# Combinations one or two a slot over 17 slots, and finer waits at the border of two kernel parts

## The chip, the cores and the metric

The kernel runs on one core of a Trainium2 chip. Its time is the device time of one execution in microseconds (us). The times in the profile come from one further execution that was traced. The engines are called PE (TensorE, matmuls), DVE (VectorE), ACT (ScalarE), POOL (GpSimd) and SP (SyncE, which here only issues DMAs). Each works through its own instruction list in order and waits on semaphores that other engines raise.

## The reference

Three layers run one after the other on 3072 tokens of 384 features. First a gated linear recurrence (4 batches, 8 heads, 768 steps, head size 48):

```python
state = alpha[t][:, None] * state + outer(k[t], v[t])
y[t]  = q[t] @ state
```

Its result, with heads joined, is `x` (3072 x 384). Then a mixture in which all four experts are computed (width 1024 each), and a block with a gated activation (width 2048):

```python
p = domain_probs / (domain_probs.sum(-1) + 1e-9)
out = sum(p[:, e:e+1] * (relu(x @ w1[e]) @ w2[e]) for e in range(4))
h = out @ w_in
result = (h * clip(h + 3, 0, 6) / 6) @ w_out
```

## The kernel before, in words

Tokens lie in six tiles of 512 columns. Every matmul is done in three passes on rounded operands: `hi` is a value rounded by ACT, `lo` is the rest, computed by DVE or POOL, and hi x hi, hi x lo and lo x hi are added up in PSUM.

**First part, slots 0 to 143.** It does the recurrence for all tiles and the two feed-forward layers for the first three tiles. A slot is one weight block of 128 hidden features. In slot g PE does `hidden(g)` (9 matmuls into one of two banks) and `project(g - 2)` (9 matmuls into three output banks 3, 4 and 5). Slots 128 to 143 are the last phase, the second layer of the third tile. There ACT does `gate_hidden` (a relu), DVE the gate's product, ACT `hidden_hi`, DVE `hidden_lo(g)`; `hidden(g + 2)` waits for the latter. ACT and POOL also round the weights of slot g + 3 (`weights_hi`, `weights_lo`). When a phase ends, `collect` copies the three output banks to `result` (1/6 scaled), and SP stores them; the first `project` of the next phase waits for each bank.

**Second part, 24 groups of two weight blocks.** The other three tiles are done with fewer products: 15 named products (P2, P4, P0, P14 and so on, in the order of `PRODUCTS`) of combinations of x tiles (`b_hi`, `b_lo`) with combinations of weights (`wform`, split into `w1_hi`, `w1_lo`). DVE's eight `mix` operations and ACT's `keep_sum` copies join products into six blocks in six banks; later products wait for mixes. `finish_block` (DVE), `block_hi` (ACT) and `block_lo` (POOL) prepare the six blocks of hidden features, and nine `unit` steps of 6 matmuls each multiply them by the second weights; DVE's `accumulate` drains each unit from one of two banks. Groups 0 to 15 are the experts, 16 to 23 the second layer. Within a group the order of PE is `COURSE`: products of group q beside units of group q - 1. Groups 0 and 16 differ. In group 0 there are no units, and the last two `project` calls of the first part stand behind P0 and P9. For group 16 all nine units of group 15 come first, since its x is their result.

**The combinations.** For group 0 and again for group 16, 14 `combine` steps on DVE (`tensor_tensor` of two 128x512 tiles in SBUF), 15 roundings on ACT (`combined_hi`) and 15 low parts (six on DVE, nine on POOL for group 0) prepare the x side. For group 0 they are written by hand into the slots from `BUILD_FROM` on: one list per engine, indexed by g - `BUILD_FROM`; DVE does the slot's part after its gate product and before `hidden_lo(g)`. For group 16 they are placed behind the accumulates of group 15.

**The weights of the second part.** POOL computes the forms of group q (`forms`, nine operations), ACT rounds them (`forms_hi`, parts 0 and 1), POOL computes their rest (`forms_lo`, parts 0 and 1: the first part has the unchanged blocks and forms 0 to 4, the second forms 5 to 10). `second_hi` and `second_lo` do the same for the second weights of the group.

In the list of POOL a group is `second_lo`, `forms_lo(q + 1, 0)`, `block_lo(q, 0)`, `forms_lo(q + 1, 1)`, `block_lo(q, 1)` to `block_lo(q, 4)`, `forms(q + 2)`. The lines of the profile: L853 `hidden`, L872 `project`, L899 `product`, L919 `unit`, L1141 `hidden_lo`, L1161 `collect`, L1190 `combine`, L1198 and L1834 `combined_lo` on DVE and POOL, L1257 `mix`, L1269 `finish_block`, L1288 `accumulate`, L1777 `weights_lo`, L1817 and L1821 the last pieces of the two parts of `forms_lo`, L1842 `block_lo`.

Of the kernel before, what the change touches and what calls it, by code (L numbers as in the profile page):

```python
# [138 lines left out]
BUILD_FROM = SLOTS - 16  # L139
# [123 lines left out]
def build(nc, qa, kk, v, dp, w, diag, level, ident, prob_scratch, out):  # L263
    TOK = TILES * TILE

    with ExitStack() as ctx:
# [280 lines left out]
        def _(sp):  # L547
# [33 lines left out]
            def store(t, k):  # L581

                sp.wait_ge(out_free, K3 * PHASES.index(("M", t)) + k + 1)
                sp.dma_start(out[:, k, t * TILE:(t + 1) * TILE], result[:, k, :]).then_inc(stored, 16)
# [53 lines left out]
            for g in range(SLOTS):  # L638
                if EARLY <= g + LOAD_AHEAD < SLOTS + RAW:
                    load_w(g + LOAD_AHEAD)  # L640
                if g in SCORE_AT and SCORE_AT[g] + QRING < CHUNKS:
                    load_qk(SCORE_AT[g] + QRING)
                if g in STATE_AT and STATE_AT[g] + 2 < CHUNKS:
                    load_v(STATE_AT[g] + 2)
                if g in PROBS_AT:
                    load_probs(*PROBS_AT[g])
                for t in range(FIRST - 1):
                    if g == M_START[t] + M_SLOTS + BEHIND:
                        for k in range(K3):
                            store(t, k)  # L650
            load_probs_late(0)
            for k in range(K3):
                store(FIRST - 1, k)
# [9 lines left out]
        def _(pe):  # L663
# [212 lines left out]
            def product(q, name):  # L876
# [3 lines left out]
                if i == 0:  # L880
                    pe.wait_ge(w1_hi_made, HI_STEPS * (q + 1))
                    pe.wait_ge(w1_lo_made, HI_STEPS * (q + 1))
# [94 lines left out]
        def _(dve):  # L977
# [185 lines left out]

            def normalise(step):
# [36 lines left out]
            def combinations(g, part):  # L1201
# [11 lines left out]
                if part == 0:  # L1213
# [4 lines left out]
                    combine(g, 1, held(g, "P2"), x(0, 1), x(1, 2), ALU.subtract)  # L1218
                    combined_lo(g, "P4")
                elif part == 1:  # L1220
                    x_ready(4)
                    combine(g, 2, x(0, 2), x(0, 2), x(2, 2), ALU.add)
                    combined_lo(g, "P0")
                    combined_lo(g, "P2")
                    combine(g, 3, held(g, "P14"), x(0, 2), x(0, 1), ALU.subtract)
                elif part == 2:
                    combined_lo(g, "P13")
                    combined_lo(g, "P11")
                    combine(g, 4, x(2, 2), x(1, 2), x(2, 2), ALU.subtract, over="P11")
                    combined_lo(g, "P14")  # L1230
                elif part == 3:
                    x_ready(6)
                    combine(g, 5, x(1, 2), x(1, 1), x(1, 2), ALU.subtract, over="P0")
                elif part == 4:
                    combined_lo(g, "P3")
                    combine(g, 6, x(0, 0), x(0, 0), x(0, 2), ALU.subtract, over="P3")
                elif part == 5:
                    combined_lo(g, "P7")
                elif part == 6:
                    x_ready(9)  # L1240
                    combine(g, 7, x(2, 0), x(2, 0), x(1, 0), ALU.add, over="P7")
                    combine(g, 8, x(0, 2), x(2, 0), x(1, 1), ALU.subtract)
                elif part == 7:
                    combine(g, 9, x(1, 0), x(1, 1), x(1, 0), ALU.subtract)
                    combine(g, 10, x(1, 0), x(1, 0), x(0, 0), ALU.add)
                else:
                    combine(g, 11, x(2, 2), x(2, 2), x(0, 0), ALU.subtract)
                    combine(g, 12, x(2, 1), x(2, 1), x(0, 1), ALU.add, over="P13")
                    combine(g, 13, x(2, 1), x(2, 1), x(0, 2), ALU.subtract)
# [98 lines left out]
            for g in range(SLOTS):  # L1348
# [28 lines left out]
                if g >= BUILD_FROM:  # L1377
                    for part in ((0,), (), (1,), (), (2,), (3,), (4,), (5,), (6,), (), (7,), (8,), (), (), (), ())[
                            g - BUILD_FROM]:
                        combinations(0, part)  # L1380
            hidden_lo(SLOTS - 1)
            for q in range(GROUPS + 1):
                beside = 0 < q < GROUPS and q != GROUPS_E
                if q == GROUPS_E or q == GROUPS:
                    for n in range(NU):
                        accumulate(q - 1, n)
                        if q == GROUPS_E and n >= 2:
                            combinations(q, n - 2)
                if q < GROUPS:
# [6 lines left out]
                    if q == GROUPS_E:  # L1396
                        combinations(q, 7)
                        combinations(q, 8)
# [3 lines left out]
                    if q == 0:  # L1402
                        collect(len(PHASES) - 1)
# [3 lines left out]
                    if q == 0:  # L1407
                        dve.wait_ge(out_free, K3 * len(PHASES))
                    mix(q, 5, 10, 4, sums[3], sums[1], stage(q, 1), ALU.add)
                    finish_block(q, 1)  # L1410
                    if beside:
# [16 lines left out]
        def _(act):  # L1428
# [201 lines left out]
            for g in range(SLOTS):  # L1630
# [22 lines left out]
                if g >= BUILD_FROM:  # L1653
                    for name in (("P4", "P0", "P2"), (), ("P13", "P11", "P14"), ("P3",), ("P7",), ("P1",), ("P8",), (),
                                 ("P5", "P12"), (), ("P9",), ("P6", "P10"), (), (), (), ())[g - BUILD_FROM]:
# [5 lines left out]
            for q in range(GROUPS):  # L1661
# [12 lines left out]
                elif q == 0:  # L1674
                    keep_sum(q, 0)
                    keep_sum(q, 1)
                else:
# [8 lines left out]
                if of_experts(q):  # L1686
                    keep_sum(q, 3)
                    if q == 0:
                        second_hi(q)
                        forms_hi(q + 1, 0)  # L1690
                        forms_hi(q + 1, 1)
# [18 lines left out]
        def _(pool):  # L1710
# [149 lines left out]
            for g in range(SLOTS):  # L1860
# [12 lines left out]
                if g >= BUILD_FROM:  # L1873
                    for name in ((), ("P2",), (), ("P11",), (), (), ("P1",), ("P8",), (), ("P5",), ("P12",), ("P9",), ("P6",), ("P10",), (),
                                 ())[
                            g - BUILD_FROM]:
                        combined_lo(0, name)
            forms(1)
            for q in range(GROUPS):
                if q:  # L1880
                    block_lo(q - 1, NB - 1)
                second_lo(q)
# [7 lines left out]
                else:  # L1890
                    if q + 1 < GROUPS:
                        forms_lo(q + 1, 0)
                    block_lo(q, 0)
                    if q + 1 < GROUPS:
# [73 lines left out]
```

## Time and profile before

| | us |
|---|---|
| median of 3 runs | 1350.63 (1350.01 to 1351.38) |
| profiled execution, its own time | 1352.57 |
| span of the profiled execution, first to last instruction | 1350.7 |
| PE busy | 1306.0 (97%) |
| POOL busy | 1015.1 (75%) |
| DVE busy | 945.2 (70%) |
| ACT busy | 612.8 (45%) |

The span is a little shorter than the profiled execution's time, which also holds what lies before the first and after the last instruction. The mean granted clock of PE is 0.99 of its full speed. In a timeline a row gives the start and the length of an instruction or a run of equal ones; a bracket gives the idle time of the engine before it and what ended it. PE's matmuls overlap: each is shown with about 0.39 us and the next starts 0.23 us after it. Times are counted from the start of the span.

### The profile page before, as it was taken

The page shows a single profiled execution, that of the slowest core. Times are in us where ns is not written, and L with a number is a line of the kernel's source. Part 1 is how long each engine was busy: PE and PEld are TensorE (multiplying, and loading weights), DVE is VectorE, ACT ScalarE, POOL GpSimd, SP SyncE. Part 2 cuts the span into 40 slices and gives each one's busy share as a digit, 9 for nine tenths or more (in the row PEclk, how much of TensorE's full clock was granted, in tenths as well). Part 3 has the DMA queues.
Part 4 walks back from the last instruction along what each step waited for, and adds up shares of the span by engine and source line. Part 5 has one row for each costly group of instructions (what it writes and reads, how often), then busy time and mean ns, then how long its engine had stood idle before and what let it go on. Part 6 is the DMA issues. An engine that isn't in the chain of part 4 may idle for free.

```text
span 1350.7 us, 33125 instructions
## 1 busy us (share of the span) xinstructions
PE 1306.0 (97%) x12146; PEld 1057.2 (78%) x12146; DVE 945.2 (70%) x1842; ACT 612.8 (45%) x1335; POOL 1015.1 (75%) x1356
## 2 busy tenths in 40 slices
PE   8899999999999999999999989999999997699999
PEld 6687887887888878887877768888888886488887
DVE  6967778777777777777756566767676766666665
ACT  5644334433455534445555444343434343455542
POOL 7976766777777777777646888787878786788872
PEclk8999999999999999999999989999999999899999
DMA  5343333333334343433223220111101010010101
GB/s 163 97 147 109 121 120 120 119 122 113 116 101 132 114 151 103 130 104 101 90 83 117 71 71 31 64 36 35 61 35 62 32 41 31 0 48 24 48 1 71
DMA packets 61070, 112.57 MB, mean 83 GB/s; under 512 B 7152, under 2 KB 31984, under 8 KB 60912
## 3 DMA queue, kind: packets, MB, share of 16 engines
q1 hardware_dynamic: 60912, 110.45, 25.8%
q8 instruction: 100, 1.64, 0.5%
q14 instruction: 58, 0.48, 0.1%
HBM read 105.66 MB, written 4.77 MB: 82 GB/s over the span
## 4 chain that ended last, share of the span: by engine, by line
PE 88%; POOL 2%; DVE 2%; issue 1%; ACT 1%; DVEq 0%; ACTq 0%; POOLq 0%
PE psum L872 22%; PE psum L853 21%; PE psum L919 21%; PE psum L899 17%; PE psum L718 2%; PE psum L710 1%; POOL h_lo L1842 1%; PE psum L784 1%; PE psum L764 1%; PE psum L754 1%; PE psum L799 1%; DVE acc L1190 1%; PE psum L701 1%; DVE acc L1288 0%; POOL w_lo L1821 0%
## 5 line engine op out<-in xcount | busy, mean ns | idle before, releaser
L1777 POOL TENSOR_TENSOR w_lo<-w_raw,w_hi 128x384 fp32r<-128x384 f32 x288 | 290.9, 1031 | 173.2 <-ACT w_hi L1525 172.9
L1842 POOL TENSOR_TENSOR h_lo<-g,h_hi 128x512 fp32r<-128x512 f32 x144 | 185.0, 1292 | 91.3 <-ACT h_hi L1602 91.2
L1518 ACT ACTIVATE h_hi<-psum 128x512 fp32r<-128x512 f32 (+1 forms) x144 | 84.8, 589 | 313.8 <-DVE psum L1123 255.9
L1602 ACT ACTIVATE h_hi<-g 128x512 fp32r<-128x512 f32 x144 | 90.6, 634 | 233.6 <-PE psum L919 126.8
L919 PE MATMUL psum<-h_hi,w_hi 128*128 128x512 f32 x432 | 170.0, 393 | 12.8 <-POOL h_lo L1842 6.7
L872 PE MATMUL psum<-h_hi,w_hi 128*128 128x512 f32 x423 | 173.4, 410 | 0.3 <-DVE result L1161 0.3
L853 PE MATMUL psum<-x_hi,w_hi 128*128 128x512 f32 (+1 forms) x432 | 166.7, 386 | 4.1 <-issue 3.4
L919 PE MATMUL psum<-h_hi,w_lo 128*128 128x512 f32 x432 | 169.9, 393 | 0.0
L919 PE MATMUL psum<-h_lo,w_hi 128*128 128x512 f32 x432 | 169.7, 393 | 0.0
L853 PE MATMUL psum<-x_lo,w_hi 128*128 128x512 f32 (+1 forms) x432 | 166.2, 385 | 0.0
L853 PE MATMUL psum<-x_hi,w_lo 128*128 128x512 f32 (+1 forms) x432 | 166.1, 384 | 0.0
L872 PE MATMUL psum<-h_hi,w_lo 128*128 128x512 f32 x423 | 165.6, 391 | 0.0
L872 PE MATMUL psum<-h_lo,w_hi 128*128 128x512 f32 x423 | 164.9, 390 | 0.0
L899 PE MATMUL psum<-b_hi,w_hi 128*128 128x512 f32 x360 | 143.4, 398 | 12.4 <-DVE psum L1257 7.1
L899 PE MATMUL psum<-b_hi,w_lo 128*128 128x512 f32 x360 | 142.3, 395 | 0.0
L899 PE MATMUL psum<-b_lo,w_hi 128*128 128x512 f32 x360 | 141.9, 394 | 0.0
L1288 DVE TENSOR_TENSOR acc<-psum,acc 128x512 f32<-128x512 f32 x135 | 93.2, 690 | 53.8 <-PE psum L919 52.8
L1525 ACT ACTIVATE w_hi<-w_raw 128x768 fp32r<-128x768 f32 x144 | 120.5, 837 | 0.1
L1123 DVE SCALAR_TENSOR_TENSOR psum<-psum,probs 128x512 f32<-128x512 f32 x88 | 61.1, 694 | 75.1 <-PE psum L853 75.1
L1257 DVE TENSOR_TENSOR psum<-psum,xa 128x512 f32<-128x512 f32 x102 | 69.6, 698 | 57.9 <-ACT xa L1578 31.1
L919 PEld LDWEIGHTS psum<-h_hi,w_hi 128*128 128x128 f32 x432 | 81.7, 189 | 32.9 <-DVE acc L1288 9.1
L1045 DVE COPY_PREDICATED p_kept<-level_sb,psum 128x128 f32<-128x128 int32 x304 | 98.2, 323 | 8.3
(151 smaller groups left out, 2910.8 us busy)
## 6 DMA issues: line engine op xcount, KB each, us to landing
w_raw<-w SPq DMA_DIRECT2D x192, 384.0 KB, 3.1
alpha_q<-qa SPq DMA_DIRECT2D x48, 256.0 KB, 3.7
k_raw<-kk SPq DMA_DIRECT2D x48, 128.0 KB, 3.4
v_sb<-v SPq DMA_DIRECT2D x48, 96.0 KB, 2.9
probs<-prob_scratch SPq DMA_DIRECT2D x12, 256.0 KB, 3.8
probs<-prob_scratch SPq DMA_DIRECT2D x4, 768.0 KB, 4.1
out<-result SPq DMA_DIRECT2D x9, 256.0 KB, 3.8
out<-xa SPq DMA_DIRECT2D x9, 256.0 KB, 2.0
```

The source lines that it names most:

```text
L853: mm = pe.matmul(h_bank[g % 2][:, cols], a, x[:, cols], start=k == 0 and i == 0, stop=k == K3 - 1 and i == 2)
L872: mm = pe.matmul(out_bank[k], a, x, start=first and i == 0, stop=(last or g == PLAIN - 1) and i == 2, skip_group_check=ph == 0)
L899: mm = pe.matmul(sums[to], a, x, start=i < len(FREED_BY) and step == 0, stop=step == 2, skip_group_check=True)
L919: mm = pe.matmul(unit_bank[at % 2], a, x, start=f == 0 and step == 0, stop=f == 1 and step == 2, skip_group_check=True)
L1045: dve.copy_predicated(dst.rearrange("p a (m r x) -> p a m r x", r=2, x=x)[:, :, :, 1, :], mask.to_broadcast([P, 4, m, x]), s[:, :, at:at + ...
L1257: dve.tensor_tensor(out, psum_sum, other, op).then_inc(mix_made, 1)
L1288: op = dve.tensor_tensor(acc[:, t, k, :], s, acc[:, t, k, :], ALU.add)
L1518: act.activation(h_at(h_hi, x_hi, g)[:, cols], h_bank[g % 2][:, cols], ACT.Relu if g < PLAIN else ACT.Copy).then_inc(hh_made, 1)
L1525: act.activation(w_hi[:, g % RING, :], w_raw[:, g % RAW, :], ACT.Copy).then_inc(w_hi_made, 1)
L1602: act.activation(h2_hi[:, b % H_RING, :], g32[:, b % G_RING, :], ACT.Copy).then_inc(block_hi_made, 1)
L1777: op = pool.tensor_tensor(w_lo[:, g % RING, cols], w_raw[:, g % RAW, cols], w_hi[:, g % RING, cols].bitcast(F32), ALU.subtract)
L1842: pool.tensor_tensor(h2_lo[:, b % H_RING, :], g32[:, b % G_RING, :], hi, ALU.subtract).then_inc(block_lo_made, 1)
```

## The change

The combinations of group 0 start one slot earlier (slot 127) and their parts are cut finer: twelve parts on DVE, at most two operations of DVE a slot, with the roundings on ACT and the low parts on POOL moved to the matching slots. The same twelve parts are used for group 16, placed behind other accumulates. P2 and P4 wait for the first three of four steps of the low weights only, and P0 for all. At the end of the first part `mix` 4 goes ahead of the last collect; the bank that mix 5 writes is copied first, and the other two are copied behind the second `finish_block`; the last stores follow that order. ACT rounds the forms of group 1 between its copies in group 0 instead of behind `second_hi`, and POOL does both parts of `forms_lo` of group 1 ahead of `second_lo`.

```diff
@@ -136,7 +136,7 @@
...
 KEEP_FROM = FIRST * PER_TILE
-BUILD_FROM = SLOTS - 16
+BUILD_FROM = SLOTS - 17
 H_RING = 9
@@ -578,9 +578,9 @@
...
-            def store(t, k):
-                sp.wait_ge(out_free, K3 * PHASES.index(("M", t)) + k + 1)
+            def store(t, k, i):
+                sp.wait_ge(out_free, K3 * PHASES.index(("M", t)) + i + 1)
                 sp.dma_start(out[:, k, t * TILE:(t + 1) * TILE], result[:, k, :]).then_inc(stored, 16)
@@ -647,10 +647,10 @@
...
                         for k in range(K3):
-                            store(t, k)
+                            store(t, k, k)
             load_probs_late(0)
-            for k in range(K3):
-                store(FIRST - 1, k)
+            for i, k in enumerate((K3 - 1, *range(K3 - 1))):
+                store(FIRST - 1, k, i)
             for g in range(2, GROUPS):
@@ -879,6 +879,8 @@
...
                     pe.wait_ge(w1_hi_made, HI_STEPS * (q + 1))
+                    pe.wait_ge(w1_lo_made, HI_STEPS * q + 3)
+                if i == 2:
                     pe.wait_ge(w1_lo_made, HI_STEPS * (q + 1))
@@ -1161,6 +1163,13 @@
...
+            def collect_last(banks=(K3 - 1,)):
+                dve.wait_ge(out_made, SLOTS)
+                dve.wait_ge(stored, 16 * K3 * (FIRST - 1))
+                for k in banks:
+                    dve.tensor_scalar(result[:, k, :], out_bank[k], 1.0 / 6.0, None, ALU.mult).then_inc(out_free, 1)
@@ -1216,35 +1225,38 @@
                     if of_experts(g):
                         dve.wait_ge(b_hi_made, 1)
                     combine(g, 1, held(g, "P2"), x(0, 1), x(1, 2), ALU.subtract)
+                elif part == 1:
                     combined_lo(g, "P4")
-                elif part == 1:
                     x_ready(4)
                     combine(g, 2, x(0, 2), x(0, 2), x(2, 2), ALU.add)
+                elif part == 2:
                     combined_lo(g, "P0")
                     combined_lo(g, "P2")
                     combine(g, 3, held(g, "P14"), x(0, 2), x(0, 1), ALU.subtract)
-                elif part == 2:
+                elif part == 3:
                     combined_lo(g, "P13")
                     combined_lo(g, "P11")
+                elif part == 4:
                     combine(g, 4, x(2, 2), x(1, 2), x(2, 2), ALU.subtract, over="P11")
                     combined_lo(g, "P14")
-                elif part == 3:
+                elif part == 5:
                     x_ready(6)
                     combine(g, 5, x(1, 2), x(1, 1), x(1, 2), ALU.subtract, over="P0")
-                elif part == 4:
                     combined_lo(g, "P3")
+                elif part == 6:
                     combine(g, 6, x(0, 0), x(0, 0), x(0, 2), ALU.subtract, over="P3")
-                elif part == 5:
                     combined_lo(g, "P7")
-                elif part == 6:
+                elif part == 7:
                     x_ready(9)
                     combine(g, 7, x(2, 0), x(2, 0), x(1, 0), ALU.add, over="P7")
+                elif part == 8:
                     combine(g, 8, x(0, 2), x(2, 0), x(1, 1), ALU.subtract)
-                elif part == 7:
+                elif part == 9:
                     combine(g, 9, x(1, 0), x(1, 1), x(1, 0), ALU.subtract)
                     combine(g, 10, x(1, 0), x(1, 0), x(0, 0), ALU.add)
-                else:
+                elif part == 10:
                     combine(g, 11, x(2, 2), x(2, 2), x(0, 0), ALU.subtract)
+                else:
                     combine(g, 12, x(2, 1), x(2, 1), x(0, 1), ALU.add, over="P13")
                     combine(g, 13, x(2, 1), x(2, 1), x(0, 2), ALU.subtract)
 
@@ -1375,17 +1387,17 @@
...
                 if g >= BUILD_FROM:
-                    for part in ((0,), (), (1,), (), (2,), (3,), (4,), (5,), (6,), (), (7,), (8,), (), (), (), ())[
-                            g - BUILD_FROM]:
-                        combinations(0, part)
+                    if g - BUILD_FROM < 12:
+                        combinations(0, g - BUILD_FROM)
             hidden_lo(SLOTS - 1)
...
                         accumulate(q - 1, n)
-                        if q == GROUPS_E and n >= 2:
-                            combinations(q, n - 2)
+                        if q == GROUPS_E:
+                            for part in ((), (), (0,), (1, 2), (3, 4), (), (5,), (6,), (7, 8))[n]:
+                                combinations(q, part)
                 if q < GROUPS:
@@ -1394,20 +1406,21 @@
...
                     if q == GROUPS_E:
-                        combinations(q, 7)
-                        combinations(q, 8)
+                        for part in (9, 10, 11):
+                            combinations(q, part)
                     mix(q, 2, 6, 2, sums[5], sums[5], stage(q, 1), ALU.add)
...
                     finish_block(q, 0)
-                    if q == 0:
-                        collect(len(PHASES) - 1)
                     if beside:
...
                     if q == 0:
-                        dve.wait_ge(out_free, K3 * len(PHASES))
+                        collect_last()
+                        dve.wait_ge(out_free, K3 * len(PHASES) - 2)
                     mix(q, 5, 10, 4, sums[3], sums[1], stage(q, 1), ALU.add)
                     finish_block(q, 1)
+                    if q == 0:
+                        collect_last(range(K3 - 1))
                     if beside:
@@ -1651,8 +1664,8 @@
...
                 if g >= BUILD_FROM:
-                    for name in (("P4", "P0", "P2"), (), ("P13", "P11", "P14"), ("P3",), ("P7",), ("P1",), ("P8",), (),
-                                 ("P5", "P12"), (), ("P9",), ("P6", "P10"), (), (), (), ())[g - BUILD_FROM]:
+                    for name in (("P4", "P0", "P2"), ("P13",), ("P11", "P14"), ("P3",), ("P7",), ("P1",), ("P8",), ("P5",),
+                                 ("P12",), ("P9",), ("P6",), ("P10",), (), (), (), (), ())[g - BUILD_FROM]:
                         combined_hi(0, name)
@@ -1674,6 +1687,8 @@
...
                     keep_sum(q, 1)
+                    act.wait_ge(h_made, made(SLOTS - 1))
+                    forms_hi(q + 1, 0)
                 else:
@@ -1686,9 +1701,8 @@
...
                     if q == 0:
+                        forms_hi(q + 1, 1)
                         second_hi(q)
-                        forms_hi(q + 1, 0)
-                        forms_hi(q + 1, 1)
                     for j in range(NB - 1):
@@ -1871,14 +1885,16 @@
...
                 if g >= BUILD_FROM:
-                    for name in ((), ("P2",), (), ("P11",), (), (), ("P1",), ("P8",), (), ("P5",), ("P12",), ("P9",), ("P6",), ("P10",), (),
-                                 ())[
-                            g - BUILD_FROM]:
+                    for name in (("P2",), (), ("P11",), (), (), ("P1",), ("P8",), ("P5",), ("P12",), ("P9",), ("P6",), ("P10",), (), (),
+                                 (), (), ())[g - BUILD_FROM]:
                         combined_lo(0, name)
...
                     block_lo(q - 1, NB - 1)
+                if q == 0:
+                    forms_lo(q + 1, 0)
+                    forms_lo(q + 1, 1)
                 second_lo(q)
@@ -1888,10 +1904,10 @@
...
                 else:
-                    if q + 1 < GROUPS:
+                    if 0 < q < GROUPS - 1:
                         forms_lo(q + 1, 0)
                     block_lo(q, 0)
-                    if q + 1 < GROUPS:
+                    if 0 < q < GROUPS - 1:
                         forms_lo(q + 1, 1)
```

## Rows read from the trace of the kernel before

**Rows 1.** The page, part 1: busy time, share and instructions of each engine.

```profile
PE 1306.0 (97%) x12146; PEld 1057.2 (78%) x12146; DVE 945.2 (70%) x1842; ACT 612.8 (45%) x1335; POOL 1015.1 (75%) x1356
```

**Rows 2.** Timeline, PE, slots 128 to 143: start, length, line, operands, [idle <-releaser].

```profile
696.92 0.39 PE L853 MATMUL psum<-x_hi,w_hi 128*128 128x512 f32 x1
...
705.72 0.47 PE L853 MATMUL psum<-x_hi,w_hi 128*128 128x512 f32 x1 [0.47 <-issue]
...
708.32 0.47 PE L872 MATMUL psum<-h_hi,w_hi 128*128 128x512 f32 x1 [0.27 <-DVE result L1161]
...
724.22 0.47 PE L853 MATMUL psum<-x_hi,w_hi 128*128 128x512 f32 x1 [1.34 <-issue]
...
765.63 0.39 PE L872 MATMUL psum<-h_hi,w_lo 128*128 128x512 f32 x1
...
767.79 0.47 PE L899 MATMUL psum<-b_hi,w_hi 128*128 128x512 f32 x1 [1.77 <-issue]
```

**Rows 3.** Timeline, PE, group 0 and the first unit.

```profile
777.95 0.40 PE L899 MATMUL psum<-b_hi,w_lo 128*128 128x512 f32 x1
...
781.16 0.48 PE L899 MATMUL psum<-b_hi,w_hi 128*128 128x512 f32 x1 [2.12 <-DVE psum L1257]
...
791.55 0.47 PE L919 MATMUL psum<-h_hi,w_hi 128*128 128x512 f32 x1 [2.69 <-POOL h_lo L1842]
```

**Rows 4.** Timeline, DVE, slots 127 to 130.

```profile
697.17 0.69 DVE L1141 TENSOR_TENSOR h_lo<-psum,h_hi 128x512 fp32r<-128x512 f32 x1 [0.66 <-ACT h_hi L1518]
...
702.50 1.09 DVE L1190 TENSOR_TENSOR g<-xa 128x512 f32<-128x512 f32 x1 [1.33 <-ACT b_hi L1550]
...
703.51 1.50 DVE L1198 TENSOR_TENSOR b_lo<-xa,b_hi 128x512 fp32r<-128x512 f32 x1
...
706.88 0.69 DVE L1141 TENSOR_TENSOR h_lo<-psum,h_hi 128x512 fp32r<-128x512 f32 x1 [0.66 <-ACT h_hi L1518]
...
707.49 1.88 DVE L1161 TENSOR_SCALAR result<-psum 128x512 f32<-128x512 f32 x3
```

**Rows 5.** Timeline, POOL, slots 141 to 143.

```profile
763.13 1.56 POOL L1817 TENSOR_TENSOR w_lo<-wform,w_hi 128x640 fp32r<-128x640 f32 x1
...
764.65 1.28 POOL L1834 TENSOR_TENSOR b_lo<-xa,b_hi 128x512 fp32r<-128x512 f32 x1
...
765.89 1.80 POOL L1821 TENSOR_TENSOR w_lo<-wform,w_hi 128x768 fp32r<-128x768 f32 x1
```

**Rows 6.** Timeline, DVE, group 0.

```profile
777.70 1.89 DVE L1161 TENSOR_SCALAR result<-psum 128x512 f32<-128x512 f32 x3 [0.68 <-PE psum L872]
...
780.32 0.70 DVE L1257 TENSOR_TENSOR psum<-psum,xa 128x512 f32<-128x512 f32 x1
...
785.07 2.48 DVE L1269 SCALAR_TENSOR_TENSOR g<-psum,probs 128x512 f32<-128x512 f32 x4
```

**Rows 7.** Timeline, POOL, group 0.

```profile
784.60 1.85 POOL L1821 TENSOR_TENSOR w_lo<-wform,w_hi 128x768 fp32r<-128x768 f32 x1
...
786.40 5.00 POOL L1842 TENSOR_TENSOR h_lo<-g,h_hi 128x512 fp32r<-128x512 f32 x4
```

**Rows 8.** Tile and line answers: count, duration ns minimum/median/maximum, first and last start.

```profile
L1190 DVE TENSOR_TENSOR xa<-xa x12: 679/1242/1566, 700.5 to 751.4; 128x512 f32<-128x512 f32 x12
...
L1777 POOL TENSOR_TENSOR w_lo<-w_raw,w_hi x288: 990/1013/1509, 33.6 to 759.5; 128x384 fp32r<-128x384 f32 x144
...
L1834 POOL TENSOR_TENSOR b_lo<-xa,b_hi x10: 1267/1288/1751, 718.8 to 1143.4; 128x512 fp32r<-128x512 f32 x10
```

**Rows 9.** Windows: stretch, busy us (x instructions) of five engines, PE clock, DMA.

```profile
766.00:771.00 5.00, 3.23 (x15) 2.68 (x15) 2.05 (x3) 0.66 (x2) 4.83 (x7) 1.00 0.01 4
781.00:786.00 5.00, 4.84 (x14) 3.79 (x15) 2.83 (x6) 0.96 (x3) 5.00 (x5) 0.66 0.57 182
```

**Rows 10.** Timeline, ACT, group 0.

```profile
785.79 2.43 ACT L1602 ACTIVATE h_hi<-g 128x512 fp32r<-128x512 f32 x4 [3.52 <-DVE g L1269]
```

**Rows 11.** Timeline, DVE, border of groups 15 and 16.

```profile
1143.50 1.73 DVE L1190 TENSOR_TENSOR acc<-acc 128x512 f32<-128x512 f32 x1 [3.29 <-POOL b_lo L1834]
```

More of the change, by code:

```diff
@@ L1225, in combinations @@
                     combine(g, 3, held(g, "P14"), x(0, 2), x(0, 1), ALU.subtract)
-                elif part == 2:
+                elif part == 3:
                     combined_lo(g, "P13")
                     combined_lo(g, "P11")
+                elif part == 4:
                     combine(g, 4, x(2, 2), x(1, 2), x(2, 2), ALU.subtract, over="P11")
                     combined_lo(g, "P14")
-                elif part == 3:
+                elif part == 5:
                     x_ready(6)
                     combine(g, 5, x(1, 2), x(1, 1), x(1, 2), ALU.subtract, over="P0")
-                elif part == 4:
                     combined_lo(g, "P3")
+                elif part == 6:
                     combine(g, 6, x(0, 0), x(0, 0), x(0, 2), ALU.subtract, over="P3")
-                elif part == 5:
                     combined_lo(g, "P7")
-                elif part == 6:
+                elif part == 7:
                     x_ready(9)
                     combine(g, 7, x(2, 0), x(2, 0), x(1, 0), ALU.add, over="P7")
+                elif part == 8:
                     combine(g, 8, x(0, 2), x(2, 0), x(1, 1), ALU.subtract)
-                elif part == 7:
+                elif part == 9:
                     combine(g, 9, x(1, 0), x(1, 1), x(1, 0), ALU.subtract)
                     combine(g, 10, x(1, 0), x(1, 0), x(0, 0), ALU.add)
+                elif part == 10:
+                    combine(g, 11, x(2, 2), x(2, 2), x(0, 0), ALU.subtract)
                 else:
-                    combine(g, 11, x(2, 2), x(2, 2), x(0, 0), ALU.subtract)
                     combine(g, 12, x(2, 1), x(2, 1), x(0, 1), ALU.add, over="P13")
```

## The prediction

> **What bounds the kernel now.** I read the page's busy shares first: TensorE (PE) is busy 97% of the span [rows 1], so only the places where PE stands still can give time. The page's slices put nearly all of those at two places, the seam between the two parts (about 700 to 792 us) and the border between group 15, the last of the experts, and group 16 (1130 to 1180). So the second view is PE's timeline over the seam. A slot, `hidden(g)` and `project(g-2)`, is 18 matmuls of 0.2268 us, 4.08 us. hidden(128) starts at 696.92; sixteen slots later the first product, P2, should start at 762.20. The last matmul before it starts at 765.63, so its successor could start at 765.86: the slots lost 3.66 us. P2 starts at 767.79, 1.93 us later still [rows 2]. Then PE runs to P12's end, waits 2.28 us before P5, and waits 2.85 us before unit(0,0) at 791.55 [rows 3]. From there to 1119 PE is solidly busy in the chain that ended last, so what is won at the seam stays won.
>
> **Who causes each wait.** The third view is the timelines of the other engines. VectorE (DVE) does in slot g: gate(g), the combinations of the slot, hidden_lo(g). hidden_lo starts 4.33 us after hidden(g) when nothing is in front (697.17, hidden(127) at 692.84), and PE's hidden(g+2) comes 0.78 us after a late one, as a lateness of more than 3.05 us (8.16 - 0.78 - 4.33) makes PE wait. In slot 128 DVE waits 1.33 us for ACT's first split, then does a combination of 1.09 and a low part of 1.5 us: 0.64 us of PE at 705.72. hidden_lo(129) then runs at 706.88, the three collects follow at 707.49, and project(128) at 708.32 waits for the first bank: 0.56 with the slow restart of PE [rows 2, 4]. Slot 132 costs 1.50 by the starts (724.22), slot 139 with three combinations about 0.63; slow restarts (0.12, 0.12 and 0.09) make up the 3.66. P2 waits for all the low weights, whose last piece ends at 767.69 on GpSimd (POOL), behind three splits in the same queue [rows 5]. P5 waits for mix 5, which stands behind the three collects [rows 6]. unit(0,0) waits for the fifth low block at 791.4, and the second group's low weights (784.60 to 786.45) stand between the first two blocks [rows 3, 7].
>
> **Part A: combinations over slots 127 to 138.** Nothing is added: the same 14 combinations and six low parts, now at most two in a slot. One takes 0.68 alone and up to 1.57 beside POOL [rows 8]. Two of them cost at most 3.1, less the 0.76 us that DVE waits for ACT anyway between gate and hidden_lo: 2.4 late, inside 3.05. So slots 131 to 138 cost nothing; POOL's splits hide in its idle time (3.3 us of work in 4.08). Slot 127 has the new wait: DVE stands for ACT's P4 split (behind it: combination 1, hidden_lo(127), gate(128)). By the offsets of slot 128 before, it ends 6.59 us after hidden(127), 2.26 late: 0.8 us to spare, and gate(128) 0.9 late, which slot 128 absorbs. What stays is the collect in slot 130: project(128) starts 1.44 us after hidden_lo(129) [rows 2, 4] and is due 2.04 after hidden(130), so it waits from a lateness of 0.35 us on. Slot 129 now has two operations in front: at 0.60 each 0.44 late, wait 0.1; at 1.43 each 2.2 late, wait 1.9. The nearest rows say mostly alone (POOL's pair ends near 704.9, the operations run 704.7 to 706.2), so I take 0.4, plus 0.1 restart. Gain 3.66 - 0.5 = 3.15; bounds 1.7 and 3.6.
>
> The collisions show in the rows of the combinations (680 to 1566 ns) and of POOL's low weights (990 to 1509 ns for the same shape) [rows 8]. The Trainium skill, "GPSIMD Engine Reference", section 8 (Key points), says that GpSimd shares its SBUF interfaces with VectorE and contends with VectorE instructions that have two SBUF inputs, which is what a combination is; the trace agrees. It speaks against spreading, since every slot has a pair of low weights to collide with; if each operation collided, the sum would be at 1.7 for this part, which is the bound above.
>
> **Part B: P2's wait.** POOL works without a break through the last slots up to 767.69, and three splits (P9, P6, P10) of 1.26 us in that chain are now done before it: 3.8 us less, so the last low weights end near 763.9, before P2 is due at 765.86. Gain 1.93 and the 0.12 restart: 2.05. Were POOL not earlier at all, the finer wait alone lets P2 and P4 start on the piece that ends at 764.69 and only P0 waits, 0.6 us: lower bound 1.4 [rows 2, 5, 8].
>
> **Part C: the border of group 0 and 1** (times as in the trace before, without the shift by A and B). P8's last matmul starts at 777.95 and ends at 778.35; mix 4 follows at 778.38 instead of behind three copies at 779.50, then one copy; mix 5 stands 0.60 and 0.82 us (a copy's step, and mix 4 to mix 5 in the trace) behind, at 779.80 instead of 780.32, P5 at 780.64 instead of 781.16: 0.52 [rows 3, 6]. PE then stands 1.76 instead of 2.28 us. After 2.28 the granted clock fell (0.66 over 781 to 786, a mix of its two levels, 1.2 and 2.4 GHz), after the 1.93 before P2 it did not (1.00) [rows 9]. So I take the full clock: P5 and P3 are six matmuls, and mix 6 comes some 0.8 us sooner. The two late copies fit on DVE before mix 6 (they end at 782.27, P3 at 782.26). Together blocks 2, 3, 4 are 1.3 us earlier on DVE: 783.7 instead of 785.07. ACT rounds them from 784.4 instead of 785.79. POOL now has the second group's low weights behind it by 779.5 (their high parts fit into ACT's idle time, 773.5 to 775.0 and 776.2 to 777.8), second_lo by 781.3 and two blocks by 783.8, so the third block starts when ACT releases it, 785.1, and three of 1.25 end at 788.85 [rows 7, 10]. Before it was 791.4. Gain 2.55; at the lower clock 1.7; with POOL's reordering alone 1.2. The price of the later collects: the last store waits for bank 1, so SP's loads for group 2 go out near 783.5 instead of 780.6, land by 787, and are first used at 788.85: hidden. In group 1 P5 is held by POOL's forms of group 2, then ACT, then the mixes; these start right after the fifth low block and so come 2.55 earlier too, with or without a slow clock in between.
>
> **Part D: the border at 1130.** DVE stands on POOL for combination 4 until 1143.50 [rows 11], unchanged. Combination 5 (0.68) moves from in front of the seventh accumulate to behind it, so unit results are drained up to 0.68 earlier and P1's split comes up to 0.68 later. I take +0.4, bounds -0.7 and +0.7. The finer wait there (P2 of group 17) is hidden: unit(16,0) waits for POOL's blocks anyway.
>
> **Sum.** 3.15 + 2.05 + 2.55 + 0.4 = 8.15 us. The span 1350.7 becomes 1342.55 and the profiled execution's 1352.57 becomes 1344.4; against the median of the runs, 1350.63, which lies 1.9 lower, I forecast 1342.5. By the bounds of the parts (1.7+1.4+1.7-0.7 and 3.6+2.05+2.6+0.7) its own range is 1341.7 to 1346.5.
>
> **Rivals.**
> 1. The clock still falls before P5. For it: a gap of 1.76 is not far below 2.28. Against it: 1.93 passed. Cost 0.85: 1343.4.
> 2. The stalls move instead of going: collisions in slots 127 to 129 leave 1.9 us before project(128) and forms of group 1 come no earlier, so the border keeps its order of waits. A 1.7, B 1.4, C 0.5 (P5 alone), D -0.7: a gain of 2.9, 1347.7; a little worse and it is no measurable change. For it: the longest rows. Against it: POOL's idle time in the slots.
> 3. Slower: POOL falls behind in slots 132 to 138, seven in a row with a pair of low weights and a split. ACT's copy of group 0's forms then holds gate(141), and PE's hidden(143) waits from a lateness of 1.1 us on. It turns the sum from 8.15 + 1.1 = 9.25 us of lateness, 1.32 a slot, that is 5.4 us of POOL in a slot of 4.08; at 10 us it gives 1351.4. For it: collisions stretch POOL's work. Against it: the longest rows, 3.02 and 1.75, make 4.8 us, 4.8 us late at the end, which leaves 1346.2 [rows 8].
>
> **Chances.** Forecast 0.62, rival 1 0.18, rival 2 0.15 (half of it within what can be told from no change, 0.2% or 2.7 us), rival 3 0.05. So faster 0.87, same 0.08, slower 0.05. For eight times in ten I take 1340.8 to 1347.3: the upper end reaches towards rival 2, the lower adds a restart or two that I kept.
>
> **What would show it.** A right: no PE wait before hidden(130), (134), (141); one below 1 us before project(128). B right: P2 directly behind project(141). C right: P5 under 1.9 us after P12, the clock at 1.00 there, low weights of group 1 before second_lo, and unit(0,0) some 2.5 us earlier against P8. D: P14 of group 16 within 0.7 us of its old place against group 15's last unit. Wrong: a new PE wait in slots 127 to 143 above 1 us, or POOL's forms(0) ending after the copy of hidden(141) is due.

## The result, and the profile after

The changed kernel took 1343.61 us (median of 4 runs, 1341.68 to 1344.81), the kernel before 1351.01 beside it: ratio 0.9943, 95% interval 0.9926 to 0.996. The forecast was 1342.5, its range 1340.8 to 1347.3. The profiled execution took 1342.51 with a span of 1340.6.

A span compares badly between single executions: hidden(128) starts at 696.92 us before and at 694.34 after, though nothing ahead of hidden(128) was changed. So I cut each trace into stages by the starts of matmuls in PE's timeline; a stage that no edit touches repeats within 0.2 us where the clock does. H128 is hidden(128), u(g,n) is unit(g,n), P14(16) is P14 of group 16:

```
us                          H128  H128-P2  P2-P8  P8-u(0,0)  u(0,0)-u(15,2)  u(15,2)-P14(16)  P14(16)-u(16,0)  u(16,0)-end
before                    696.92    70.87   9.71      14.05          340.49            24.59            21.52       172.55
after                     694.34    65.67   9.63      11.50          340.39            25.02            21.53       172.52
1 slots only              694.86    65.69   9.63      14.06          340.43            24.60            21.67       172.46
2 border only             697.61    70.84   9.67      11.50          340.39            24.59            21.50       172.50
3 finer wait only         697.84    68.98  10.31      14.07          341.61            24.61            21.68       172.50
4 group 16 as before      693.95    65.70   9.62      11.52          340.40            24.61            21.55       172.45
5 collects as before      696.91    65.69   9.63      12.09          340.44            25.02            21.59       172.43
6 forms as before         694.84    65.69   9.63      14.04          340.35            24.66            21.52       173.47
7 two moves               694.90    65.28   9.63      11.51          340.43            21.94            21.52       172.49
8 two moves and keeps     696.43    65.28   9.63      11.51          340.41            20.56            21.32       172.46
```

The change gained 5.20 us up to P2, 0.08 to P8, 2.55 to unit(0,0) and 0.10 in the units; it lost 0.43 at the border of groups 15 and 16. That is 7.5 us; the medians differ by 7.4. The spans differ by 10.1; the other 2.6 us are the head start at H128.

PE's timeline after, at the places of [rows 2, 3] (start, length, line, operation, [idle <-releaser]; line numbers have moved):

```profile
704.32 0.39 PE L853 MATMUL psum<-x_hi,w_lo 128*128 128x512 f32 x1
704.83 0.47 PE L872 MATMUL psum<-h_hi,w_hi 128*128 128x512 f32 x1
...
759.79 0.39 PE L872 MATMUL psum<-h_hi,w_lo 128*128 128x512 f32 x1
760.01 0.39 PE L901 MATMUL psum<-b_hi,w_hi 128*128 128x512 f32 x1
...
770.79 0.40 PE L901 MATMUL psum<-b_hi,w_lo 128*128 128x512 f32 x1
772.70 0.47 PE L901 MATMUL psum<-b_hi,w_hi 128*128 128x512 f32 x1 [1.51 <-DVE psum L1269]
...
781.14 0.47 PE L921 MATMUL psum<-h_hi,w_hi 128*128 128x512 f32 x1 [1.62 <-POOL h_lo L1856]
```

project(128) at 704.83 is 0.28 us late, and no other matmul of the sixteen slots is. P2 stands directly behind project(141). P5 waits 1.51 us instead of 2.12, unit(0,0) 1.62 instead of 2.69.

DVE after, answering [rows 4] (slots 127 to 129) and [rows 6]:

```profile
695.84 1.09 DVE L1199 TENSOR_TENSOR g<-xa 128x512 f32<-128x512 f32 x1 [1.33 <-ACT b_hi L1563]
...
701.99 0.89 DVE L1207 TENSOR_TENSOR b_lo<-xa,b_hi 128x512 fp32r<-128x512 f32 x1
702.81 0.68 DVE L1199 TENSOR_TENSOR g<-xa 128x512 f32<-128x512 f32 x1
703.41 0.68 DVE L1143 TENSOR_TENSOR h_lo<-psum,h_hi 128x512 fp32r<-128x512 f32 x1
704.01 1.87 DVE L1163 TENSOR_SCALAR result<-psum 128x512 f32<-128x512 f32 x3
...
770.53 0.69 DVE L1269 TENSOR_TENSOR xa<-psum,xa 128x512 f32<-128x512 f32 x1 [1.37 <-PE psum L901]
771.14 0.68 DVE L1171 TENSOR_SCALAR result<-psum 128x512 f32<-128x512 f32 x1
771.86 0.70 DVE L1269 TENSOR_TENSOR psum<-psum,xa 128x512 f32<-128x512 f32 x1
...
775.79 2.48 DVE L1281 SCALAR_TENSOR_TENSOR g<-psum,probs 128x512 f32<-128x512 f32 x4
```

The wait for the first split (1.33) is now in slot 127, where it delays nothing. Slot 129 puts two operations (0.89 and 0.68, nearly alone) ahead of hidden_lo(129), and the collects behind it make project(128) late. At the border mix 4 follows P8, one copy follows mix 4, and mix 5 is at 771.86.

POOL after, answering [rows 5, 7]:

```profile
756.13 1.84 POOL L1835 TENSOR_TENSOR w_lo<-wform,w_hi 128x768 fp32r<-128x768 f32 x1
...
769.86 1.88 POOL L1835 TENSOR_TENSOR w_lo<-wform,w_hi 128x768 fp32r<-128x768 f32 x1
771.66 1.86 POOL L1841 TENSOR_TENSOR w_lo<-w_raw,w_hi 128x768 fp32r<-128x768 f32 x1
773.44 2.58 POOL L1856 TENSOR_TENSOR h_lo<-g,h_hi 128x512 fp32r<-128x512 f32 x2
777.22 3.77 POOL L1856 TENSOR_TENSOR h_lo<-g,h_hi 128x512 fp32r<-128x512 f32 x3 [1.20 <-ACT h_hi L1615]
```

The low weights of group 0 end at 757.97, 2.04 us before P2. The second group's end at 771.7, ahead of second_lo, and two blocks are done before the third is released: POOL, which had no pause there before, now waits 1.20 us for ACT's rounding.

The clock's windows, answering [rows 9] (stretch, busy us of five engines, PE clock, DMA):

```profile
771.00:776.00 5.00, 3.31 (x13) 2.10 (x12) 4.81 (x9) 0.93 (x2) 5.00 (x4) 1.00 0.43 156
776.00:781.00 5.00, 3.25 (x13) 2.10 (x12) 3.57 (x6) 4.25 (x8) 3.80 (x5) 1.00 0.52 159
781.00:786.00 5.00, 4.86 (x21) 4.05 (x22) 0.69 (x1) 0.40 (x1) 5.00 (x10) 1.00 0.01 3
```

The clock is at 1.00, the 2.4 GHz level, behind P5's wait and behind unit(0,0)'s.

### The profile page after: what moved, and what is told of

It is laid out like the page before. It is cut to its first block, busy times and chain, and to the rows that moved or that the text cites. A ratio compares the mean times of both kernels' runs of the same rounds, so it can differ in the third digit from the quotient of the medians.

```text
span 1340.6 us, 33149 instructions
## 1 busy us (share of the span) xinstructions
PE 1300.2 (97%) x12146; PEld 1052.9 (79%) x12146; DVE 940.8 (70%) x1842; ACT 612.7 (46%) x1335; POOL 1012.6 (76%) x1356
## 4 chain that ended last, share of the span: by engine, by line
PE 89%; DVE 2%; POOL 2%; issue 1%; ACT 1%; DMA 0%; SPq 0%; DVEq 0%; ACTq 0%; POOLq 0%
PE psum L872 23%; PE psum L853 22%; PE psum L921 20%; PE psum L901 16%; PE psum L718 2%; PE psum L710 1%; PE psum L784 1%; PE psum L764 1%; PE psum L754 1%; PE psum L799 1%; DVE acc L1199 1%; POOL h_lo L1856 1%; PE psum L701 1%; DMA w_raw<-w 0%; DVE psum L1269 0%
```

## Experiments

**1. Slots only.** The kernel before with part A's edits for group 0; group 16 keeps the old spreading, and P2's wait and the border stay.

```diff
-BUILD_FROM = SLOTS - 16
+BUILD_FROM = SLOTS - 17
...
-                    for part in ((0,), (), (1,), (), (2,), (3,), (4,), (5,), (6,), (), (7,), (8,), (), (), (), ())[
-                            g - BUILD_FROM]:
-                        combinations(0, part)
+                    if g - BUILD_FROM < 12:
+                        combinations(0, g - BUILD_FROM)
...
```

> Slots alone: the combinations, roundings and low parts of group 0 one or two a slot from slot 127; the old wait for all low weights, the old collect and border, group 16 as before. Stages by starts of matmuls: hidden(128) to P2 took 70.87 us before and 65.67 after the whole change, P8 to unit(0,0) 14.05 and 11.50, unit(15,2) to P14 of group 16 24.59 and 25.02. Theory (POOL's earlier queue, not the finer wait, removes P2's wait): 65.7, 14.05 and 24.6, and about 5.2 us less than before. Rival (the finer wait does it): P2 still waits about 1.9 us, 67.6 in the first stage.

Measured: ratio 0.9954 (0.9938 to 0.997), H128 to P2 65.69, all later stages as before. POOL's low weights end at 758.54, 2.01 us before P2; the three splits no longer stand among its last rows. So the spreading brings the whole 5.2 us, P2's wait included; the finer wait adds nothing to it.

**2. Border only.** The kernel before with part C's edits.

```diff
-                    if q == 0:
-                        collect(len(PHASES) - 1)
...
+                        collect_last()
+                        dve.wait_ge(out_free, K3 * len(PHASES) - 2)
...
+                if q == 0:
+                    forms_lo(q + 1, 0)
+                    forms_lo(q + 1, 1)
                 second_lo(q)
...
```

> The border alone: mix 4 ahead of the last collect, two banks late, forms of group 1 rounded earlier on ACT and their low parts ahead of second_lo on POOL; old slots, old wait, old group 16. Theory (the border's gain is independent of the slots): hidden(128) to P2 70.9, P8 to unit(0,0) 11.5, about 2.6 us less than before. Rival (it needs the slots, because POOL ends the low weights of group 0 only at P2 and the forms of group 1 come 4 us later): P8 to unit(0,0) about 12.8.

Measured: ratio 0.9979 (0.9969 to 0.9989); only P8 to unit(0,0) moved, 14.05 to 11.50. So the border's gain does not need the slots, and parts A and C add up.

**3. Finer wait only.**

```diff
                     pe.wait_ge(w1_hi_made, HI_STEPS * (q + 1))
+                    pe.wait_ge(w1_lo_made, HI_STEPS * q + 3)
+                if i == 2:
                     pe.wait_ge(w1_lo_made, HI_STEPS * (q + 1))
```

> The kernel before with the finer wait alone: P2 and P4 wait for three of the four steps of low weights, P0 for all. Theory: P2 comes directly behind project(141), 68.9 us after hidden(128) instead of 70.87, P0 then waits some 0.6 us, and hidden(128) to P8 takes 79.2 instead of 80.58. Rival (P0 waits for all of it and nothing is won): 80.6 to P8.

Measured (one execution): 68.98 to P2, 79.29 to P8, a gain of 1.29, but 1353.45 us in all. Its H128 started 0.92 late, and 1.1 us were given back behind unit(0,0). The windows show where, first of this kernel:

```profile
791.00:796.00 5.00, 4.80 (x11) 3.80 (x12) 0.69 (x1) 0.37 (x1) 5.00 (x11) 0.50 0.00 0
796.00:801.00 5.00, 5.00 (x21) 4.09 (x20) 2.56 (x4) 3.33 (x6) 5.00 (x5) 0.88 0.20 65
```

then of the kernel before:

```profile
791.00:796.00 5.00, 4.45 (x13) 3.54 (x14) 0.69 (x1) 0.00 (x0) 5.00 (x11) 0.66 0.00 0
796.00:801.00 5.00, 5.00 (x24) 4.11 (x23) 3.15 (x5) 3.56 (x6) 5.00 (x5) 1.00 0.14 37
```

unit(0,0) starts at 791.2 and 791.55, after waits of 3.60 and 2.69 us; here the clock stays at the lower level, 1.2 GHz, for the whole first window and into the second (0.50, 0.88 against 0.66, 1.00). By these shares (0.50 is a window all at the lower level) PE ran 6.2 us at half speed instead of 3.4, by estimate 1.4 us of work. One execution can't tell whether the finer wait brought this or chance did.

**4. Group 16 as before.** The changed kernel with the old nine parts at group 16.

```diff
-                        if q == GROUPS_E:
-                            for part in ((), (), (0,), (1, 2), (3, 4), (), (5,), (6,), (7, 8))[n]:
-                                combinations(q, part)
+                        if q == GROUPS_E and n >= 2:
+                            combinations_old(q, n - 2)
```

> The changed kernel with the order of group 16 as before. Theory (the new order there costs 0.43 us: combination 2 starts beside POOL's P2 low part, and units 7 and 8 run at the lower clock from their start): unit(15,2) to P14 of group 16 24.6 instead of 25.02. Rival (the 0.43 is chance from one execution to the next): 25.0.

Measured (one execution, 1341.57): unit(15,2) to P14(16) is 24.61, the 0.4 us back. The rows show where the two orders part. First DVE, then POOL, after:

```profile
1125.25 0.68 DVE L1300 TENSOR_TENSOR acc<-psum,acc 128x512 f32<-128x512 f32 x1
1125.85 0.68 DVE L1207 TENSOR_TENSOR b_lo<-acc,b_hi 128x512 fp32r<-128x512 f32 x1
1126.45 1.79 DVE L1199 TENSOR_TENSOR acc<-acc 128x512 f32<-128x512 f32 x1
...
1133.33 1.73 DVE L1199 TENSOR_TENSOR acc<-acc 128x512 f32<-128x512 f32 x1 [3.28 <-POOL b_lo L1848]
```

```profile
1126.08 1.61 POOL L1848 TENSOR_TENSOR b_lo<-xa,b_hi 128x512 fp32r<-128x512 f32 x1 [2.89 <-ACT b_hi L1563]
```

and DVE and POOL of experiment 4:

```profile
1124.91 0.68 DVE L1207 TENSOR_TENSOR b_lo<-acc,b_hi 128x512 fp32r<-128x512 f32 x1
1125.51 0.68 DVE L1350 TENSOR_TENSOR acc<-psum,acc 128x512 f32<-128x512 f32 x1
1126.23 1.34 DVE L1199 TENSOR_TENSOR acc<-acc 128x512 f32<-128x512 f32 x1
```

```profile
1125.74 1.28 POOL L1897 TENSOR_TENSOR b_lo<-xa,b_hi 128x512 fp32r<-128x512 f32 x1 [2.90 <-ACT b_hi L1612]
```

The new spreading puts P4's low part behind the accumulate, so that POOL's split starts beside it and takes 1.61 us instead of 1.28; the next combination ends 0.55 us after POOL's split in both kernels. These 0.33 us run on through the next accumulate and ACT's and POOL's part of P13 to combination 4 (1133.33). In experiment 4 the split starts beside the accumulate, which reads PSUM, and takes 1.28; there the combination that starts during it is the one stretched, to 1.34. The Trainium skill, "GPSIMD Engine Reference", section 8 (Key points), names this contention: VectorE instructions with two SBUF inputs contend with GpSimd. The trace agrees with 1.61 against 1.28.

That these 0.33 us are the whole loss is not shown. Experiment 6 below has the new order at group 16 too, with the same late rows on POOL and DVE:

```profile
1129.10 1.61 POOL L1847 TENSOR_TENSOR b_lo<-xa,b_hi 128x512 fp32r<-128x512 f32 x1 [2.89 <-ACT b_hi L1563]
```

```profile
1136.34 1.73 DVE L1199 TENSOR_TENSOR acc<-acc 128x512 f32<-128x512 f32 x1 [3.28 <-POOL b_lo L1847]
```

Combination 4 starts 11.79 us after its unit(15,2), as after the change (11.80), and yet its border took 24.66. What differs is the clock, here from 9.5 us behind unit(15,2) on, after the change and in experiment 6:

```profile
1131.00:1136.00 5.00, 1.82 (x5) 0.94 (x4) 2.67 (x3) 0.75 (x2) 3.51 (x3) 0.50 0.00 0
```

```profile
1134.00:1139.00 5.00, 1.05 (x5) 0.57 (x4) 2.66 (x3) 0.77 (x2) 3.53 (x3) 0.98 0.00 0
```

So the new order cost 0.4 us in two executions (after and experiment 5, with the clock down early) and 0.07 in a third. The old order took 24.59 to 24.61 in all five of its executions, also where PE ran all of unit(15,8) at the lower clock. The late combination and the early fall of the clock seem to be needed together; why the clock fell later in experiment 6 stays open, and so the rival, chance between executions, is not ruled out.

**5. Collects as before, in the changed kernel.**

```diff
+                    if q == 0:
+                        collect(len(PHASES) - 1)
...
-                        collect_last()
-                        dve.wait_ge(out_free, K3 * len(PHASES) - 2)
+                        dve.wait_ge(out_free, K3 * len(PHASES))
...
```

> The changed kernel with the three last collects back in front of mix 4 and the old order of the stores; POOL's and ACT's new order of group 1's forms stays. It tells apart what the terms of part C are worth, by the time from P8's first matmul to unit(0,0)'s, 14.05 us before and 11.50 after. By the prediction's terms the clock falls again behind the longer wait before P5, and only POOL's reordering is left, 1.2 us: 12.85. By theory 2 (POOL's queue alone held unit(0,0), DVE's part is 0.52 us and the clock stays full, as it did in the two kernels that had the long wait again) it is 12.0. The stretch up to P2 stays at 65.7. The one profiled run should be 0.5 to 1.4 us above the changed kernel's.

Measured (one execution, 1345.73): P8 to unit(0,0) 12.09. PE and then a window:

```profile
775.89 0.47 PE L901 MATMUL psum<-b_hi,w_hi 128*128 128x512 f32 x1 [2.12 <-DVE psum L1269]
...
784.32 0.47 PE L921 MATMUL psum<-h_hi,w_hi 128*128 128x512 f32 x1 [1.59 <-POOL h_lo L1855]
```

```profile
776.00:781.00 5.00, 4.56 (x18) 2.97 (x19) 3.65 (x7) 1.93 (x4) 3.17 (x4) 1.00 0.49 161
```

P5's wait is 2.12 again, to the hundredth that of [rows 3], but the clock stays at 1.00. So beside the new order of the forms the collects are worth 0.59, and that order, with the clock full, 1.96. The 12.0 of theory 2 came near, but not its reason: unit(0,0) follows P5 by 8.43 us here and by 8.44 after the change, so with the new order it goes with P5 and not with POOL's queue alone.

The 12.85 was not put to the test, since the clock did not fall. What a fall costs can be read from experiment 1, which has the old border and the same wait, but the full clock. PE, DVE and a window of it:

```profile
773.85 0.48 PE L899 MATMUL psum<-b_hi,w_hi 128*128 128x512 f32 x1 [2.12 <-DVE psum L1310]
...
784.24 0.47 PE L919 MATMUL psum<-h_hi,w_hi 128*128 128x512 f32 x1 [2.66 <-POOL h_lo L1894]
```

```profile
776.94 2.48 DVE L1322 SCALAR_TENSOR_TENSOR g<-psum,probs 128x512 f32<-128x512 f32 x4
```

```profile
774.00:779.00 5.00, 3.92 (x15) 2.40 (x14) 3.65 (x7) 1.98 (x4) 5.00 (x5) 1.00 0.49 159
```

DVE's four blocks start 3.09 us after P5 here, and 3.91 in the kernel before [rows 3, 6], where the clock was at 0.66: the fall cost DVE 0.82. unit(0,0) comes 10.39 after P5 in both, so with the old order of the forms the fall cost it nothing. Experiment 3 has the 2.12 wait too, with 1.00 until after P5. What made the clock fall behind it in the execution of [rows 9] stays open.

**6. Forms as before, in the changed kernel.**

```diff
-                    forms_lo(q + 1, 0)
-                    forms_lo(q + 1, 1)
...
-                    if 0 < q < GROUPS - 1:
+                    if q + 1 < GROUPS:
                         forms_lo(q + 1, 0)
```

(and ACT's roundings back behind second_hi.)

> The changed kernel with POOL's and ACT's forms of group 1 back in their old places, between the low blocks of group 0; the order of mix 4 and the collects stays new. Same stretch, P8's first matmul to unit(0,0)'s. If the prediction's terms add up, 0.52 us of the earlier P5 and 0.8 us of the clock remain: 12.75. If POOL's queue holds unit(0,0) (second_lo, two low parts of the forms and five low blocks without a break, 12.7 us of work), it is 14.05 however early DVE is. P5 itself should start as early against P8 as in the changed kernel.

Measured (one execution, 1346.01): 14.04, nothing gained, though P5 was as early as after. Of it, PE and then POOL:

```profile
773.22 0.47 PE L901 MATMUL psum<-b_hi,w_hi 128*128 128x512 f32 x1 [1.51 <-DVE psum L1269]
...
784.20 0.77 PE L921 MATMUL psum<-h_hi,w_hi 128*128 128x512 f32 x1 [4.03 <-POOL h_lo L1855]
```

```profile
771.37 1.82 POOL L1840 TENSOR_TENSOR w_lo<-w_raw,w_hi 128x768 fp32r<-128x768 f32 x1 [8.06 <-ACT w_hi L1599]
...
777.31 1.84 POOL L1834 TENSOR_TENSOR w_lo<-wform,w_hi 128x768 fp32r<-128x768 f32 x1
779.11 4.94 POOL L1855 TENSOR_TENSOR h_lo<-g,h_hi 128x512 fp32r<-128x512 f32 x4
```

From 771.37 to 784.05 POOL has no pause: 12.7 us, as in the trace before (778.71 to 791.4). It starts when ACT has rounded the group's second weights, for which POOL stood 8.06 us; the new order does the forms in that idle time. With the old order POOL's queue held unit(0,0), and DVE's earlier P5 gave nothing, at a clock of 1.00 (773 to 778). (Its last stage is 0.95 longer: the clock is at 0.50 over 1170 to 1175.)

**7. Two moves.** Experiment 4 with P11's split ahead of P13's (combination 4 overwrites P11 and waited for both), and combination 3 of group 0, with ACT's rounding of P14, a slot later.

```diff
-HELD = {"P4": ((0, 1), 0), "P0": ((1, 2), 1), "P2": (None, 2), "P13": ((2, 1), 0), "P11": ((2, 2), 0), "P14": (None, 4),
+HELD = {"P4": ((0, 1), 0), "P0": ((1, 2), 1), "P2": (None, 2), "P11": ((2, 2), 0), "P13": ((2, 1), 0), "P14": (None, 4),
...
-                    for name in (("P4", "P0", "P2"), ("P13",), ("P11", "P14"), ("P3",), ("P7",), ("P1",), ("P8",), ("P5",),
+                    for name in (("P4", "P0", "P2"), ("P11",), ("P13",), ("P14", "P3"), ("P7",), ("P1",), ("P8",), ("P5",),
...
```

> The changed kernel with group 16's old spreading of the combinations, and two moves of one step each: P11's split goes in front of P13's on ACT and POOL, so that combination 4, which overwrites P11, no longer waits for P13's low part (DVE stands 3.28 us for it in the trace of the changed kernel); and combination 3 of group 0 goes from slot 129 to slot 130. If DVE's wait for POOL is what holds P14 at the border to group 16, unit(15,2) to P14 falls from 25.0 (24.6 with the old spreading) to 20.4 to 20.6; if the accumulates or ACT's roundings hold it, it stays above 23. The 0.28 us wait before project(128) and its slow restart go: 65.3 instead of 65.7 from hidden(128) to P2. In all about 4.6 us faster than the changed kernel, some 1339.0 against its 1343.6; unchanged if the wait moves to the next split.

Measured: 1340.45 us, ratio 0.9927 (0.991 to 0.9943). H128 to P2 is 65.28, sixteen slots of 4.08 without a loss. The border is 21.94, not 20.4 to 20.6. The 3.28 us wait is gone (combination 4 follows the accumulate at 1132.24); DVE's next wait, and ACT ahead of it, show what was late in its place:

```profile
1132.24 1.33 DVE L1199 TENSOR_TENSOR acc<-acc 128x512 f32<-128x512 f32 x1
...
1142.85 1.30 DVE L1319 TENSOR_TENSOR psum<-psum,xa 128x512 f32<-128x512 f32 x2 [1.25 <-ACT xa L1640]
```

```profile
1141.63 0.63 ACT L1612 ACTIVATE b_hi<-acc 128x512 fp32r<-128x512 f32 x1 [1.04 <-DVE acc L1199]
1142.16 0.58 ACT L1640 ACTIVATE xa<-psum 128x512 f32<-128x512 f32 x1
```

The mixes waited for ACT's keeps, which stood behind the last roundings.

**8. The keeps forward as well.**

```diff
-                    for name in SPLITS[:-3]:
+                    for name in SPLITS[:-5]:
...
-                    for name in SPLITS[-3:]:
+                    for name in SPLITS[-5:-1]:
...
+                    keep_sum(q, 2)
+                    combined_hi(q, SPLITS[-1])
```

> As the kernel with the two moves, and ACT's three keeps of group 16 (the copies of the group's sum) brought forward, in front of P5's rounding and of P10's. If ACT's keeps behind the last rounding hold unit(16,0), P14 to unit(16,0) falls from 21.5 to about 20.3 and the whole by 1 to 2 us more than the two moves alone; if POOL's blocks hold it, P14 to unit(16,0) stays at 21.5 or grows, and the kernel is no faster than with the two moves.

Measured: 1338.58 us, ratio 0.9908 (0.9893 to 0.9923), the fastest version here. The whole fell by 1.9, as expected, but in the other stage: the border fell by another 1.38, to 20.56, so the keeps were experiment 7's miss, and P14 to unit(16,0) fell by 0.2 of the 1.2 expected: the next mixes stand behind five combinations on DVE, and a product on PE waits for them, as DVE and PE show:

```profile
1144.19 6.80 DVE L1199 TENSOR_TENSOR acc<-acc 128x512 f32<-128x512 f32 x5
1150.91 1.28 DVE L1319 TENSOR_TENSOR psum<-psum,xa 128x512 f32<-128x512 f32 x2
```

```profile
1154.77 0.76 PE L901 MATMUL psum<-b_hi,w_hi 128*128 128x512 f32 x1 [3.63 <-DVE psum L1319]
```

## Why the prediction was right, and where it was not

**A: right.** 3.15 foreseen. Before, the slots lost 3.66; after, they lose 0.39 (65.67 less 65.28), a gain of 3.27. The wait that stayed is the one named, in the place named, at 0.28 and a slow restart.

**B: right, by the stronger of its two reasons.** 2.05 foreseen; 1.93 up to P2 and 0.08 behind it. POOL was done 2.04 us before P2 was due, so the finer wait hid behind it (experiment 1). Alone it gave 1.29, a little under the 1.4 given as the lower bound.

**C: right, 2.55 foreseen and measured.** The times after the edit were worked out engine by engine, and they came: the last low block was due 10.90 us after the start of P8's last matmul (788.85 less 777.95), and ended 10.89 after it. "At the lower clock 1.7; with POOL's reordering alone 1.2" was not put to the test, since both suppose a fallen clock and no run with the new order had one. The rows do not speak against it: in the new order the third block waits for ACT, and so for DVE, so an estimate from DVE's 0.82 us (experiment 5) leaves 1.73 of the 2.55 and 1.14 of the 1.96.

Two smaller steps failed. The clock was taken to fall after the long wait; behind the same wait it stayed at 1.00 in three of four executions. And rival 2's "C 0.5 (P5 alone)", with the forms no earlier, was nothing in experiment 6. The terms are a chain and not a sum: only when POOL's queue is shortened do the 0.59 of the collects, and by the estimate the clock, count.

**D: wrong sign.** It was taken as +0.4, and 0.43 was lost, inside the bounds of 0.7. "DVE stands on POOL for combination 4 until 1143.50, unchanged" failed: measured from unit(15,2), combination 4 started after 11.80 us instead of 11.46. I counted operations that changed places with accumulates, and not which of them then lie beside POOL; and the term left out the clock: where it fell later, the late combination cost 0.07 (experiment 6).

**The rivals.** The clock did not fall behind P5's wait, here or in the five other executions with the shorter wait. That the shorter wait is the reason is not shown, since it mostly stayed full behind the longer one too. The stalls did not move: the wait before project(128) is 0.28, where the rival had 1.9, since the two operations ahead of hidden_lo(129) took 0.89 and 0.68. POOL did not fall behind: it ended its low weights early. The gain was 7.5 us by stages where 8.15 was foreseen; D, 0.83 off, is the one term that was off by more than 0.12.

## What to carry to other kernels

Before a gain is split over edits, look for an engine that works without a pause up to the event that ends last: here an edit off that engine was worth nothing until its queue was shortened, and then the next waits counted. When a short operation changes places with another, look at what the neighbour engine does at that moment, not only at the order. Hold the explanation of a small loss against every other run that has the same order. Compare stages between fixed events, since the start of a program can differ by more than the change.

## What was not expected of the hardware

Two things. The stretch ahead of hidden(128), which no experiment meant to change, ended anywhere from 693.95 to 697.84 us; the windows differ there in granted clock (over 10 to 20 us 0.86 in the trace before, 1.00 after, 0.78 in experiment 3). That is not all of it, since experiment 8 has 1.00 there and 696.43; the rest stays open. And the same wait of 2.12 us before P5 was followed by a clock of 0.66 in one execution and by 1.00 in three others, so a wait's length alone did not say whether the clock falls.
